# The order of VectorE's, ScalarE's and GpSimd's preparation work at the stage borders of a chain of attention and two MLPs

### What is the reference?

```python
kv = np.einsum('bhsd,bhse->bhde', k, v)          # 8 batches, 8 heads, 576 tokens, head_dim 64
o = np.einsum('bhsd,bhde->bhse', q, kv)
x = o / np.sqrt(np.mean(o * o, axis=-1, keepdims=True) + 1e-06) * g_norm   # as (4608, 512)
h = np.maximum(np.maximum(x @ w1, x @ w2), x @ w3)   # w: 512 x 768
y = h @ w_out                                        # 768 x 512
r = np.maximum(y @ w_in, 0.0)                        # w_in: 512 x 2048
out = (s * (r * r) + b) @ w_out2                     # 2048 x 512
```

### What was edited?

No operation is added or taken away but for one subtraction of a weight block that was done in two parts and is now one. On SyncE, loads of two `wo2` tiles come one step earlier, and the loads of the `g` tiles wait for other counts. GpSimd starts its fourth weight sum at another semaphore. On VectorE the splits of `w` in the first batch stand later in their step, the `h` sums of the last batch are spread over four steps, the second `win` sum comes earlier, and after the first pass the `g` sums and splits are interleaved with the last rows. On ScalarE the roundings follow suit, and in the first and the last chunk of the first pass `finish_row2` stands behind two copies.

```diff
@@ -526,10 +526,6 @@
...
                 if c == NCH - 1 and i > 0:
                     sp.wait_ge(m_done[3], n)
-                    if i == 1:
-                        sp.wait_ge(y_ready, 4 + 7 * c)
-                        load_wo2(6)
-                        load_wo2(7)
                     if i <= 6:
                         load_wo2(i - 1)
...
@@ -539,6 +535,11 @@
...
                 if n > 0:
                     store_row1(n - 1)
+                if n == STEPS - NP:
+                    sp.wait_ge(y_ready, 4 + 7 * c)
+                    sp.wait_ge(m_done[3], n)
+                    load_wo2(6)
+                    load_wo2(7)
             store_row2(STEPS - 1)
             store_row1(STEPS - 1)
...
@@ -549,10 +550,10 @@
...
             for t in range(-1, TILES):
                 if t + 2 < TILES:
-                    sp.wait_ge(g_summed, 4 * (t + 1) + 2)
+                    sp.wait_ge(g_summed, 4 * (t + 1) + 3)
                     load_raw(S1, t + 2)
-                    sp.wait_ge(g_summed, 4 * (t + 1) + 3)
                     load_raw(A11, t + 2)
+                    sp.wait_ge(g_summed, 4 * (t + 1) + 4)
                     sp.wait_ge(g_ready, G_PLACE[A12, t + 1])
                     load_raw(A12, t + 2)
...
@@ -587,7 +588,7 @@
...
                 pool.wait_ge(w_in[n], 32)
                 if n == 3:
-                    pool.wait_ge(x_new_ready, PAIRS)
+                    pool.wait_ge(x_ready, 5)
                 elif n == 4:
                     pool.wait_ge(x_ready, 7)
...
@@ -1084,6 +1085,8 @@
...
                 for n in range(Q):
                     copy_tu2(b, n, par)
+                    if at_start(b) and n in (3, 6):
+                        round_w(5 if n == 3 else 8)
                     if n in (1, 4, 7):
                         copy_h21(b, n - 1, m, par)
...
@@ -1139,7 +1142,7 @@
...
                             round_x(b + 1, 4)
                         if at_start(b):
-                            for w in {0: (3,), 1: (4,), 3: (5, 6), 4: (7,), 6: (8,)}.get(n, ()):
+                            for w in {0: (3,), 1: (4,), 3: (6,), 4: (7,)}.get(n, ()):
                                 round_w(w)
                     else:
...
@@ -1233,15 +1236,14 @@
...
                 if last:
                     round_win(0)
+                    round_win(1)
                 elif c > 0:
                     round_h(c + 1, 2)
...
                 copy_y21(c, 0)
                 copy_y21(c, 1)
-                if last:
-                    round_win(1)
-                else:
+                if not last:
                     for s in range(2 if c == 0 else 5, 7):
                         round_h(c + 1, s)
...
@@ -1313,7 +1315,7 @@
...
 
                 if k in g_sum:
-                    act.wait_ge(g_summed, 4 * t + (S1, S3, S2, S4).index(k) + 1)
+                    act.wait_ge(g_summed, 4 * t + (S1, S2, S3, S4).index(k) + 1)
                 else:
                     act.wait_ge(raw_in[k], 16 * (t + 1))
...
@@ -1338,7 +1340,6 @@
...
                 if n == 0:
                     round_win(2)
-                    round_win(3)
                 elif c == 0 and i < 5:
                     round_win(i + 3)
...
@@ -1346,22 +1347,25 @@
...
                 elif i >= 2:
                     round_wo2(6 if i == 2 else i - 3)
-                if n > 0:
+                crowded = c in (0, NCH - 1)
+                if n > 0 and not crowded:
                     finish_row2(n - 1)
                 if n + 1 < STEPS:
                     copy_s1(n + 1)
                 copy_u3(n)
+                if n == 0:
+                    round_win(3)
+                if n > 0 and crowded:
+                    finish_row2(n - 1)
                 if n > 0:
                     finish_row1(n - 1)
...
                         round_wo2(7)
                     if i == 7:
+                        round_g(A11, 0)
                         round_wo2(5)
-                        round_g(A11, 0)
             copy_c21(STEPS - 1)
-            finish_row2(STEPS - 1)
-            finish_row1(STEPS - 1)
 
             def copy_bs1(t):
...
@@ -1397,24 +1401,30 @@
...
                 nc.scalar.activation(out_sb[t % 2][1][:, 0:N2], out_x[t % 2], ACT.Copy).then_inc(o21_ready, 1)
 
-            for t in range(-1, TILES):
+            round_g(S1, 0)
+            copy_bs1(0)
+            round_g(S2, 0)
+            round_g(A12, 0)
+            finish_row2(STEPS - 1)
+            finish_row1(STEPS - 1)
+            round_g(S3, 0)
+            round_g(A11, 1)
+            round_g(A22, 0)
+            round_g(S4, 0)
+            for t in range(TILES):
                 ahead = t + 1 < TILES
+                copy_bu2(t)
                 if ahead:
                     round_g(S1, t + 1)
-                if t >= 0:
-                    copy_bu2(t)
-                if ahead:
                     round_g(S2, t + 1)
                     round_g(A12, t + 1)
-                if t >= 0:
-                    copy_bu3(t)
+                copy_bu3(t)
                 if ahead:
                     round_g(S3, t + 1)
...
                 if t + 2 < TILES:
                     round_g(A11, t + 2)
-                if t >= 0:
-                    copy_o21(t)
+                copy_o21(t)
                 if ahead:
                     round_g(A22, t + 1)
...
@@ -1474,16 +1484,14 @@
...
                                         ALU.subtract).then_inc(x_ready, 1)
 
-            def split_w(n, s=slice(0, 7)):
+            def split_w(n):
 
                 if n < POOL_W:
...
                 else:
                     dve.wait_ge(w_rounded, n - POOL_W + 1)
-                split = nc.vector.tensor_tensor(w_lo[n][:, s, :, :], w_sum[n][:, s, :, :],
-                                                w_hi[n][:, s, :, :].bitcast(F32), ALU.subtract)
-                if s.stop == 7:
-                    split.then_inc(w_ready, 1)
+                nc.vector.tensor_tensor(w_lo[n][:, :, :, :], w_sum[n][:, :, :, :], w_hi[n][:, :, :, :].bitcast(F32),
+                                        ALU.subtract).then_inc(w_ready, 1)
 
             def h_free(b, n, m, par):
...
@@ -1707,10 +1715,6 @@
...
                         else:
                             split_x(b, 3)
-                    elif at_start(b) and n in (1, 3, 4, 6, 7):
-                        split_w(3 if n == 1 else n + 1)
-                    elif at_start(b) and n == 5:
-                        split_w(6, slice(4, 7))
                     elif at_end(b) and n in (6, 8):
                         split_e(n // 2 - 3, 0)
...
@@ -1751,6 +1755,8 @@
...
                     elif n == 0 and not at_start(b):
                         max_h12(b - 1, Q - 1, 1 - par)
+                    if at_start(b) and n == 1:
+                        split_w(3)
                     if more:
                         if n in (1, 4):
...
@@ -1772,8 +1778,8 @@
...
                             if not at_end(b, 1):
                                 attention("T0", b + 2)
-                    if n == 4 and at_start(b):
-                        split_w(6, slice(0, 4))
+                    if at_start(b) and n in (2, 3, 4, 5, 6):
+                        split_w(n + 2)
                     if n == 0:
                         if at_start(b):
...
@@ -1782,12 +1788,8 @@
...
                             split_w(2)
                     if not more:
-                        if n == 3:
-                            sum_h(0, 3)
-                            sum_h(0, 2)
-                        if n == 4:
-                            sum_h(0, 1)
-                            sum_h(0, 4)
+                        if 2 <= n < 6:
+                            sum_h(0, (3, 2, 1, 4)[n - 2])
                         if n == 7:
                             split_e(0, 1)
...
@@ -1836,6 +1838,7 @@
...
                         split_first_y(part)
                     sum_win(0)
+                    sum_win(1)
                 else:
                     if c == 0:
...
@@ -1849,7 +1852,6 @@
...
                 if last:
                     split_win(0)
-                    sum_win(1)
                 else:
                     sum_h(c + 1, 1)
...
@@ -1930,24 +1932,26 @@
...
                                         ALU.subtract).then_inc(wo2_ready, 1)
 
-            def sum_g(t):
-
-                dve.wait_ge(raw_in[S1], 16 * (t + 1))
-                dve.wait_ge(raw_in[A22], 16 * (t + 1))
-                if t == 0:
-                    dve.wait_ge(m_done[3], STEPS)
-                nc.vector.tensor_tensor(g_sum[S1][:, :, :], g_raw[S1][:, :, :], g_raw[A22][:, :, :],
-                                        ALU.add).then_inc(g_summed, 1)
-                dve.wait_ge(raw_in[A11], 16 * (t + 1))
-                nc.vector.tensor_tensor(g_sum[S3][:, :, :], g_raw[A11][:, :, :], g_raw[S1][:, :, :],
-                                        ALU.subtract).then_inc(g_summed, 1)
-                dve.wait_ge(g_summed, 4 * t + 1)
```

(55 more changed lines are left out.)

### What does the profiler show before the change?

The page is one execution under the profiler, slowest core; times in us unless marked ns, Lnnn a source line. Parts: engine busy times, 40 slices in busy tenths (PEclk is TensorE's granted clock), DMA queues, the critical chain, the costliest instruction groups (busy, mean ns, idle before and its releaser), DMA issues.

```text
span 1428.5 us, 25459 instructions
## 1 busy us (share of the span) xinstructions
PE 1380.2 (97%) x10028; PEld 1354.0 (95%) x10028; DVE 1019.2 (71%) x1472; ACT 755.2 (53%) x1219; POOL 48.6 (3%) x52
## 2 busy tenths in 40 slices
PE   7889999999999999999999999999879999999998
PEld 5789999999999999999899999999879999999998
DVE  5777777676767768888885665756897776677763
ACT  5565555555555535555575665656664444444442
POOL 4410000000000020000000000000000000000000
PEclk9899999999999999999999999999999999999999
DMA  9322322322232044544634535444564343434330
GB/s 247 85 84 68 108 76 81 104 74 83 78 102 65 19 143 167 221 155 148 192 107 150 154 106 158 132 124 140 175 187 139 128 135 133 132 126 140 132 120 30
DMA packets 197974, 176.77 MB, mean 124 GB/s; under 512 B 53472, under 2 KB 166112, under 8 KB 197856
## 3 DMA queue, kind: packets, MB, share of 16 engines
q1 hardware_dynamic: 194656, 173.97, 39.0%
q10 hardware_dynamic: 3200, 1.18, 0.3%
HBM read 104.33 MB, written 70.78 MB: 123 GB/s over the span
## 4 chain that ended last, share of the span: by engine, by line
PE 55%; DVE 5%; ACT 1%; issue 1%; DMA 1%; SPq 0%; DVEq 0%; ACTq 0%
PE pair L627 31%; PE pair L912 25%; DVE win_lo L1628 1%; DMA wo_sum<-in_moe_w_out_dram 1%; DVE g_lo L1956 1%; DVE y_lo L1661 0%; ACT win_hi L1200 0%; DVE row L1911 0%; DVE y_sum L1649 0%; ACT row L1310 0%; DMA g_raw<-g_scratch 0%; DVE win_sum L1621 0%; DVE win_sum L1619 0%; DVE wo_lo L1930 0%; DVE row L1903 0%
## 5 line engine op out<-in xcount | busy, mean ns | idle before, releaser
L627 PE MATMUL pair<-x_hi,w_hi 128*128 128x288 f32 x1008 | 306.3, 304 | 11.9 <-DVE h_sb L1517 4.6
L627 PE MATMUL pair<-x_lo,w_hi 128*128 128x288 f32 x1008 | 300.5, 298 | 0.0
L627 PE MATMUL pair<-x_hi,w_lo 128*128 128x288 f32 x1008 | 299.4, 297 | 0.0
L912 PE MATMUL pair<-wo_hi,g_hi 128*128 128x256 f32 x1008 | 287.0, 285 | 7.7 <-DVE g_lo L1956 5.8
L912 PE MATMUL pair<-wo_lo,g_hi 128*128 128x256 f32 x1008 | 286.6, 284 | 0.0
L912 PE MATMUL pair<-wo_hi,g_lo 128*128 128x256 f32 x1008 | 286.5, 284 | 0.0
L627 PEld LDWEIGHTS pair<-x_hi,w_hi 128*128 128x128 f32 x1008 | 192.1, 191 | 17.6 <-issue 7.4
L912 PEld LDWEIGHTS pair<-wo_hi,g_hi 128*128 128x128 f32 x1008 | 194.7, 193 | 8.7 <-DVE g_lo L1956 6.4
L912 PEld LDWEIGHTS pair<-wo_hi,g_lo 128*128 128x128 f32 x1008 | 194.9, 193 | 0.0
L912 PEld LDWEIGHTS pair<-wo_lo,g_hi 128*128 128x128 f32 x1008 | 194.9, 193 | 0.0
L627 PEld LDWEIGHTS pair<-x_hi,w_lo 128*128 128x128 f32 x1008 | 192.6, 191 | 0.0
(11 more groups left out here) (186 smaller groups left out, 2666.9 us busy)
## 6 DMA issues: line engine op xcount, KB each, us to landing
g_scratch<-row SPq DMA_DIRECT2D x96, 384.0 KB, 2.7
g_raw<-g_scratch SPq DMA_DIRECT2D x72, 512.0 KB, 3.6
h_scratch<-h_sb SPq DMA_DIRECT2D x24, 576.0 KB, 3.6
h_raw<-h_scratch SPq DMA_DIRECT2D x6, 2304.0 KB, 8.6
y_scratch<-y_sb SPq DMA_DIRECT2D x12, 768.0 KB, 4.7
y_raw<-y_scratch SPq DMA_DIRECT2D x6, 1536.0 KB, 7.6
out_dram<-out_sb SPq DMA_DIRECT2D x36, 256.0 KB, 2.4
q_in<-in_q_dram SPq DMA_DIRECT2D x60, 144.0 KB, 2.7
```

Of the source, the lines that this page charges most:

```text
L627: mm = nc.tensor.matmul(bank, w[:, kt, :], m[:, kt, :], start=start and kt == 0 and n == 0, stop=kt == kts - 1 and n == 2, skip_group_chec ...
L912: mm = nc.tensor.matmul(bank, g[k][:, j, :], w[j][:, m, :], start=start and place == 0 and n == 0, stop=place == NP - 1 and n == 2, skip_g ...
```

### What were the times without the change?

| what | value |
|---|---|
| median of 3 runs | 1431.13 us (1429.72 to 1432.56) |
| the profiled execution: its time | 1430.39 us |
| its span | 1428.5 us |
| mean granted TensorE clock | 0.986 |
| TensorE (matmuls) busy | 1380.2 us, 97% |
| VectorE busy | 1019.2 us, 71% |
| ScalarE busy | 755.2 us, 53% |
| GpSimd busy | 48.6 us, 3% |

### Did it help?

The kernel needs nearly the same time, 0.41% less.

The changed kernel took 1424.32 us (median of 5 runs, 1423.55 to 1429.07) beside 1431.13 us before, a ratio of 0.9959 with a 95% interval of 0.994 to 0.9978: faster by 6.8 us (1431.13 us is also the median of the five runs of the kernel before). The forecast was a gain of 15 us, to 1416 us. The time lies inside the stated range of 1407 to 1426 us; the gain falls 8 us short. The profiled execution was the longest of the five, 1429.07 us with a span of 1427.2 us at a mean granted clock of 0.984; the other four had 0.988 to 0.990. So a difference of 1 or 2 us in this one trace is not to be trusted, and the account by stages further down uses a second trace.

What follows compares the result with a forecast made beforehand. TensorE, busy for 97% of the span, was taken to bound the kernel, so only its losses at stage borders could return. The terms 7 + 4 + 3 + 3 - 2 = 15 us gave 1416 us, range 1407 to 1426 us.

Steps and rivals of the forecast that it cites:

- the late finish: Last chunk, first pass: row 2 finished about 2.5 us later, so loads behind its store start later; costs up to 2 us.
- the border as a gain of 4 us: Border of the passes: S1's residual straight after its own sum, other sums later; 3 us back, about 1 us of clock.
- The rival way that was named: All seven last steps: 2.5 us of VectorE wait each, 17 us lost, 1441 us; slower by over 0.2%: 0.07.
- End of the pass: First pass's end: weight tiles 6 and 7 asked for one step earlier, ending TensorE's wait for VectorE's row addition; 7 us.
- Start of the pass: Pass start: a weight tile's rounding no longer precedes the copy TensorE waited 3.3 us for; 2 us, 1 us of clock.
- First batch: First batch: weight subtractions move behind the attention work for which TensorE waited 5.0 us; 3 us gained.
- Last batch: Last batch: the change gives about nothing.
- half-speed work: Clock gains beside removed waits: some 2 us at the first pass's end, about 1 at the border, 1 at the pass start.

Runs made afterwards that it cites:

- the changed kernel's repeat: The changed kernel run once more with no edit: 1424.22 us, ratio 0.995 to the kernel before.
- the five variants: Changed kernel with row 2 finished early, 1418.05 us; sum S3 early, 1425.76; both, 1419.40; old border and row 2 early, 1413.42; old border alone, 1419.71.

### Why was the prediction wrong?

**The outcome and its cause.** The kernel got 6.8 us faster (1431.13 to 1424.32 us) where 15 us were forecast. The gains came about as large as forecast or larger: with the two moves that cost time put back, the kernel takes 1413.4 us, 17 us less than before (1430.5 us beside it), where the prediction had 13 us for the same moves. The change lost about 10 of these again by two moves of its own. In the last chunk of the first pass ScalarE finishes row 2 behind two copies; with that alone put back the kernel took 1418.05 us after 1424.22, 6.2 us less. And at the border of the passes the first `g` sums and splits stand ahead of the last rows; with that alone put back, on VectorE, ScalarE and SyncE together, it took 1419.7 us, 4.5 us less (3.6 us when each is taken against the kernel before that ran beside it). In the sum, the border was 8 us worse than forecast and the late finish 4 us, and the other moves 4 us better. That the time still fell inside the range of 1407 to 1426 us is luck: without these 4 us, most of them from a stage that the prediction put at nothing, it would have been 1428 us.

**The step that failed first: the border as a gain of 4 us.** The prediction took TensorE's wait of 5.8 us for residuals of `g`, let the sum and residual of S1 come first, and counted 3 us of wait and 1 us of clock as won. That wait did go, to 0.5 us. But what comes first pushes back what the next tile's loads wait for: the sum S3, which reads the buffers that they fill, and, next in SyncE's queue, the stores of the last rows. VectorE stood still for 3.5 us for the first `g` blocks, which had not landed, with the last rows' squares behind it, and did four more `g` operations ahead of S3. The loads went out 16.2 us after the last row-2 addition instead of 8.6. The next tile's first sum followed 29.4 us after that addition, in the old order 21.7. Moving the sum S3 ahead of the last rows did not help (1425.76 us after 1424.22): the loads then stood behind the store, and again went out 16.2 to 16.4 us after the addition. TensorE had its first products sooner and then waited 4.8 us (1.4 before) for ScalarE's copy, which itself stood behind a rounding that waited 4.1 us for a load. TensorE's matmuls are the same in all kernels and in the same order, so the starts of the same matmul can be compared: beside the kernel before, TensorE was 3.4 us further ahead at first (from 9.9 to 13.3 us), and within the next 160 matmuls it lost 8.8 us, for 4.5 us ahead in the end; with the border as before the lead stayed at 9.8 to 10.4 us throughout. So a term of +4 measured -3.6 to -4.6. I priced the wait at the first product and did not follow the chain to the second tile. How the cost is shared between VectorE's order, ScalarE's and SyncE's was not tested.

**The size of the late finish: 2 us forecast, 6.2 us measured.** The mechanism was seen: ScalarE finishes row 2 later, SyncE stores it later, and behind the store in the same in-order queue stands the load of a `wo2` tile that had landed just as VectorE wanted it. The amount was not. VectorE waited 4.9 us for it, since the load went out 2.9 us later against VectorE's work (0.2 us ahead of the row-2 addition instead of 3.1) and then its second half took 5.5 us to land instead of 3.6. The prediction had put the delay at 2.5 us, took up to 2 of it as lost, and counted nothing for a slower landing. VectorE is as busy as TensorE in this chunk (35.8 and 34.3 us of 38 in the kernel before), so the wait passed on in full: TensorE stood still for 6.4 us, and the granted clock between the same two matmuls, 1.00 in the kernel before and 0.99 with row 2 finished early, was 0.93. The rival way that was named, a wait in all seven last steps, did not come true: the other `wo2` loads cost VectorE 2.3 us in all from 975 us on, 0.7 of it from 1010 us on. Only the last was that late, because the sum of that tile alone stands early in VectorE's step.

That the wait stands on the issuing engine is also what the Trainium skill states in "DMA: Bandwidth & Descriptors", "Anatomy of one DMA — SWDGE (gpsimd) path": semaphore waits happen on the issuing sequencer before dispatch, and the DMA engines only consume their queues. That section is on GpSimd's path and the loads here are SyncE's; the traces agree for these: the issue of the load began 0.4 us after that of the store that had waited, each time.

**The gains, term by term** (from the trace of the changed kernel's repeat, beside the kernel before). End of the pass, forecast 7 us: loading two `wo2` tiles one step earlier brought 5.3 us (TensorE was 12.7 us ahead at matmul 6760 and 18.0 at 6800), where the wait of 5.0 us and the low clock had been; with row 2 finished early it was 6.1 us. Of the 2 us of clock in this term not all came: from 980 to 1012 us the granted clock rose from 0.89 to 0.95. Start of the pass, forecast 3 us: 4.2 us (8.0 to 12.2), with the waits for the copy down from 3.3 to 0.6 us and the granted clock from 660 to 740 us up from 0.98 to 1.00. First batch, forecast 3 us: 4.6 us in this trace, 1.5 in the first one and 3.6 to 5.6 in the five variants, so this term is no better known than that. Its mechanism was half right: the wait of 5.0 us went, but for another addition of VectorE there, of the `h` rows, TensorE now waited 6.2 us after 2.0, and all its waits in the first 120 us fell from 18.5 to 16.9 us only. The rest came with the clock, 0.87 after 0.83 from 30 to 70 us and 1.00 after 0.93 from 70 to 120. Last batch, forecast nothing: 3.4 us (4.6 to 8.0). There TensorE had waited 2.6 us once for VectorE, with a clock of 0.96 from 500 to 540 us; now it waited 0.4 us, and the clock was 1.00. The waits of the kernel before held those 2.6 us, and the prediction passed over them. None of these four was isolated by a run of its own; that they are worth 17 us together is measured.

**The clock.** The prediction counted half-speed work only beside waits that would go. It also comes back beside new waits: with the late load the granted clock was 0.93 and 0.94 in the two traces over the 200 matmuls before the border, where the kernel before had 1.00; in the 200 matmuls at the border it was 0.82 and 0.81 after 0.90, and from 1090 to 1420 us 1.00 again. The Trainium skill says in "TensorE: Matmul & The Clock Gate", "Part 1: The HAM clock gate", that an idle TensorE falls to half its clock and that activity releases it; the traces agree for this stage: the stretch with the wait of over 6 us had 0.93, the same stretch without it 0.99 to 1.00.

### What carries over to other kernels?

Before moving an operation later because nothing on the busiest engine wants it soon, follow what it releases: here a store, and behind the store, in the same in-order queue, the load of a quite other tile. Price a border not by the first product that can start, but by the chain to the second tile: how late do its loads go out, what do they wait for, and what stands next in line behind that. And when a reordering gains less than its removed waits are worth, lay the two traces side by side by the start of the same matmul: the stages where the lead shrinks name the moves to undo.

### What did the runs show of the hardware that was not expected?

The load of the last `wo2` tile, two pieces of 256 KB, was itself slower in every trace in which it went out late. From the issue of its second piece to landing it took 3.7 us in the kernel before, 3.6 to 3.8 us in the three kernels with row 2 finished early, and 5.5 to 6.1 us in all four traces with row 2 finished late. In these four the DMA engines moved only 20 to 34 GB/s in the microsecond before it landed, against 300 in the kernel before and 305 with row 2 finished early. In each a 384 KB row store was issued 0.3 us behind the load, against 1 us with row 2 finished early. That the near store slowed it was not tested, and the other loads of the chunk speak against so simple a reason: with a row store only 0.04 us behind them, most took 3.6 to 4.4 us. The cause stays open.

One unchanged kernel's executions differ by as much as the effects under study: the changed kernel had a mean granted clock of 0.984 in the execution of 1429.07 us and 0.988 to 0.990 in those of 1423.55 to 1424.57 us. Of 1427 us, 0.004 to 0.006 less clock is 6 to 9 us of full-speed cycles, an estimate that is enough for the 5 us between them. The clock doesn't order the executions in general, though: in the repeat 1423.20 us came with 0.987 and 1425.89 us with 0.989. A single trace would have said that the change gained 1.3 us.
